# Chunked attention beside two gated layers: another layout of the values and the probabilities

## What was changed

From round 4 on the values of two chunks are loaded side by side as 128 keys (one load of 128 rows, where two loads of 64 rows filled every second block of a zeroed tile), and stand as the stationary operand in blocks of 128x64, one for each pair of chunks and head. The probabilities are the moving operand with 128 columns, and are padded: `probs_t` has a zero half for the keys of the other chunk, and ScalarE fills the rest with four copies out of PSUM instead of one. The mixes of the rounds from 16 on go into bank 3 instead of the bank of the scores. In a unit the mix comes after the product `one` instead of before it, and ScalarE's and VectorE's orders change around it. The place of `probs_t` had been used to prepare weights, so three other buffers prepare the first 12 operands where two prepared 16; and the first sum of the inputs of the next pass, which lies over `probs_t`, is made a unit later.

```diff
@@ -37,7 +37,7 @@
 PIECES_1 = 18
 PIECES = 34
 
-MADE_0 = 16
+MADE_0 = 12
 MADE_1 = 4 * PIECES_1
 MADE = MADE_1 + 7 * (PIECES - PIECES_1)
 
@@ -185,7 +185,9 @@
         out_chain2 = over(chain_at + 6 * N, "out_chain2", [P, 2, N])
         prep_b = over(chain_at + 8 * N, "prep_b", [P, U])
         x_raw = over(x_at, "x_raw", [P, 5, 2, N])
-        stage_c = over(x_at + 8 * N, "stage_c", [P, U])
+        probs_t = over(x_at + 8 * N, "probs_t", [P, GROUP, 2, CH])
+        prep_x1 = over(x_at + 2 * N, "prep_x1", [P, U])
+        prep_x3 = over(x_at + 6 * N, "prep_x3", [P, U])
         x_tile = over(split_at, "x_tile", [P, 2, 2, KT, N], F32R)
         x2_tile = over(split_at, "x2_tile", [P, KT, N])
         prep_early = over(split_at + KT * N, "prep_early", [P, 3, U])
@@ -195,7 +197,7 @@
         g_hi = over(temp_at + N, "g_hi", [P, 2, N], F32R)
         g_lo = over(temp_at + 3 * N, "g_lo", [P, 2, N], F32R)
         g_full = over(temp_at + 3 * N, "g_full", [P, 2, N])
-        prep_temp = over(temp_at + 5 * N, "prep_temp", [P, U])
+        stage_c = over(temp_at + 5 * N, "stage_c", [P, U])
         probs = over(temp_at + 7 * N, "probs", [P, N])
         hg = over(temp_at, "hg", [P, 2, N])
         hg12 = over(temp_at + 2 * N, "hg12", [P, N])
@@ -232,6 +234,9 @@
         out_ps = [bank(3), bank(4), bank(5), bank(7)]
         out_x, out_y, out_z = banks[:, 0:2, 0:N], banks[:, 6:8, 0:N], banks[:, 3:5, 0:N]
 
+        def mix_ps(a):
+            return att_ps if a < 2 * NR + 8 else bank(3)
+
         def x_bank(p, u):
             return bank((0, 2, 1)[u % 3] if second(p) else (6, 7)[u % 2])
 
@@ -248,6 +254,7 @@
                 self.q = inputs[:, 0:N]
                 self.k = inputs[:, N:3 * N].rearrange("p (h c s) -> p h c s", h=2, s=CH)
                 self.v = inputs[:, 3 * N:5 * N]
+                self.v_pairs = inputs[:, 3 * N:4 * N]
                 self.inputs = inputs
 
         def early_in(r):
@@ -347,7 +355,7 @@
         def prep_buffer(at):
 
             if at < MADE_0:
-                return (stage_c, prep_temp)[at % 2][:, :], prep0_stored[at % 2], at // 2
+                return (stage_c, prep_x1, prep_x3)[at % 3][:, :], prep0_stored[at % 3], at // 3
             if at < MADE_1:
                 b, used = (at - MADE_0) % 3, (at - MADE_0) // 3
                 return prep_early[:, b, :], prep_stored[b], used
@@ -611,7 +619,8 @@
                 if NR <= a <= 2 * NR:
                     pe.wait_ge(x_lo_ready, a)
                 elif a > 2 * NR:
-                    pe.wait_ge(x_saved, a - 2 * NR)
+                    pe.wait_ge(x_saved, min(a - 2 * NR, 8))
+                    pe.wait_ge(shifted, a)
                 if a > 2 * NR + 7 and a % 8 == 0:
                     pe.wait_ge(y21_ready, (a - 2 * NR) // 8 - 1)
                 for c in range(GROUP):
@@ -623,15 +632,34 @@
             def transpose_probs(a, way=USUAL):
                 pe.wait_ge(probs_ready, a + 1)
                 if a >= 2:
-                    pe.wait_ge(probs_t_copied, a - 1 if a < NR else a)
+                    pe.wait_ge(probs_t_copied, min(a - 1, NR))
+                if a > NR:
+                    pe.wait_ge(probs_turned, 4 * (a - NR))
                 for b in range(GROUP // 2):
                     last = pe.transpose(way.tr[:, b * P:(b + 1) * P], way.probs[:, b * P:(b + 1) * P], ident[:, :])
                 last.then_inc(probs_t_done, 1)
 
-            def mix(a, way=USUAL):
+            def mix(a):
+
+                p = max(a - 2 * NR, 0) // 8
+                pe.wait_ge(v_loaded, DMA * (a - EARLY + 2))
+                pe.wait_ge(turned_zeroed, 2 * (p + 1))
+                pe.wait_ge(probs_turned, 4 * (a - NR + 1))
+                if a > 2 * NR:
+                    pe.wait_ge(x_saved, a - 2 * NR)
+                if p > 1:
+                    pe.wait_ge(y12_ready, p - 1)
+                for bh in range(GROUP):
+                    h, b = bh % 2, bh // 2
+                    last = pe.matmul(mix_ps(a)[h * CH:(h + 1) * CH, b * P:(b + 1) * P],
+                                     USUAL.v_pairs[:, bh * CH:(bh + 1) * CH],
+                                     probs_t[:, bh, :, :].rearrange("p c s -> p (c s)"), start=True, stop=True)
+                last.then_inc(mixed_done, 1)
+
+            def first_mix(a, way):
 
                 if way is USUAL:
-                    pe.wait_ge(v_loaded, 2 * DMA * (a - EARLY + 1))
+                    pe.wait_ge(v_loaded, 2 * DMA)
                 else:
                     pe.wait_ge(early_v_loaded[a], 2 * DMA)
                 pe.wait_ge(probs_t_copied, a + 1)
@@ -882,10 +910,10 @@
                 first_unit(p, 2 if p == 0 else 0)
                 for u in range(1, n_units(p)):
                     attends = p + 1 < MLP1
+                    one, two, three, four, five = order(p)[0:5]
+                    unit(p, u, one)
                     if attends and 2 <= u <= 9:
                         mix(round_of(p + 1, u - 2))
-                    one, two, three, four, five = order(p)[0:5]
-                    unit(p, u, one)
                     if attends and u <= 8:
                         scores(round_of(p + 1, u - 1))
                     unit(p, u, two)
@@ -908,11 +936,14 @@
                 high = way.inputs[CH:P, 0:4 * N].rearrange("p (a n) -> p a n", a=2)[:, :, 0:N]
                 act.dma_start(high, q_k[a, CH:P, :].rearrange("p (a n) -> p a n", a=2)).then_inc(done, DMA)
 
-            def load_v(a, way=USUAL, done=v_loaded):
+            def load_v(a):
+                act.dma_start(USUAL.v_pairs, v[a - NR, :, :]).then_inc(v_loaded, DMA)
+
+            def load_first_v(a, way, done):
                 for h in range(2):
                     rows = slice(h * CH, (h + 1) * CH)
                     into = way.v[rows, :].rearrange("p (c h s) -> p h c s", h=2, s=CH)[:, h, :, :]
-                    act.dma_start(into, v[a, rows, :].rearrange("p (c s) -> p c s", s=CH)).then_inc(done, DMA)
+                    act.dma_start(into, v_first[a, rows, :].rearrange("p (c s) -> p c s", s=CH)).then_inc(done, DMA)
 
             def exponentiate(a, way=USUAL):
                 act.wait_ge(shifted, a + 1)
@@ -921,9 +952,19 @@
                     act.wait_ge(scores_done, a + 1)
                     load_qk(a + 1)
 
-            def copy_probs_t(a, way=USUAL):
+            def copy_probs_t(a, way):
                 act.wait_ge(probs_t_done, a + 1)
                 act.activation(way.probs, way.tr, ACT.Copy).then_inc(probs_t_copied, 1)
+
+            def turn(a):
+
+                act.wait_ge(probs_t_done, a + 1)
+                act.wait_ge(mixed_done, a)
+                for c in range(2):
+                    for h in (c, 1 - c):
+                        pairs = USUAL.tr[h * CH:(h + 1) * CH, :].rearrange("p (b c s) -> p b c s", c=2, s=CH)
+                        into = probs_t[c * CH:(c + 1) * CH, h:GROUP:2, c, :]
+                        act.activation(into, pairs[:, :, c, :], ACT.Copy).then_inc(probs_turned, 1)
 
             def make_x_hi(a, way=USUAL):
                 act.wait_ge(mixed_done, a + 1)
@@ -935,11 +976,14 @@
 
                 act.wait_ge(mixed_done, a + 1)
                 p, k = (a - 2 * NR) // 8, (a - 2 * NR) % 8
+                if p == 0 and k == 4:
+                    for b in (1, 2):
+                        act.wait_ge(prep0_stored[b], DMA * MADE_0 // 3)
                 r, hf = k // 2, k % 2
                 if p and k == 0:
                     act.wait_ge(combo_lo_ready, combos(p - 1, 6))
                 into = x_raw[:, r // 2:4:2, r % 2, hf * (N // 2):(hf + 1) * (N // 2)]
-                act.activation(into.rearrange("p h (c s) -> p h c s", s=HALF), by_chunk(USUAL.att), ACT.Copy)\
+                act.activation(into.rearrange("p h (c s) -> p h c s", s=HALF), by_chunk(mix_ps(a)), ACT.Copy)\
                    .then_inc(x_saved, 1)
                 if a < n_rounds - 1:
                     load_v(a + 1)
@@ -1171,24 +1215,25 @@
                 for u in range(12):
                     if u:
                         copy_chain(p, u - 1, 3)
-                    if attends and 2 <= u <= 9:
-                        save_x(round_of(p + 1, u - 2))
                     if u % 2:
                         tanh1(p, u - 1)
                     if p or u:
                         copy_chain(p, u, 1)
+                    if attends and 2 <= u <= 9:
+                        save_x(round_of(p + 1, u - 2))
                     if attends and 1 <= u <= 8:
                         exponentiate(round_of(p + 1, u - 1))
                     if u % 2:
                         tanh21(p, u - 1)
                     copy_chain(p, u, 2)
-                    if attends and 1 <= u <= 8:
-                        copy_probs_t(round_of(p + 1, u - 1))
                     if u % 2:
                         tanh12(p, u - 1)
-                    if u in (9, 11):
-                        split_part(p, (u - 9) // 2)
+                    if attends and 1 <= u <= 8:
```

(59 more changed lines are left out.)

## The program it belongs to

```python
scores = scale * np.matmul(q_c, k_c.transpose(0, 1, 2, 4, 3))   # 64 x 64 in a chunk
scores = scores - np.max(scores, axis=-1, keepdims=True)
attn = np.exp(scores)
attn = attn / (np.sum(attn, axis=-1, keepdims=True) + 1e-09)
out = np.matmul(attn, v_c)
# layer 1: d_ff 1536
gate = 1.0 / (1.0 + np.exp(-(x @ w_gate)))
x = gate * (x @ w_val) @ w_out
# layer 2: d_ff 2048
h = x @ w_in
g = np.where(h >= 1, h, np.where(h <= -1, 0.0, (h + 1) ** 2 / 4.0))
return g @ w_out
```

## The kernel as it stood

| | before |
|---|---|
| median of 3 runs | 1730.12 us (1730.03 to 1737.3) |
| time of the profiled execution | 1732.66 us |
| its span | 1730.8 us |
| PE busy | 1670.3 us (97%) |
| VectorE (DVE) busy | 1099.5 us (64%) |
| ScalarE (ACT) busy | 787.4 us (45%) |
| GpSimd (POOL) busy | 433.7 us (25%) |
| DMA queue q10 (ScalarE's loads) | 51264 packets, 29.90 MB, 6.9% |
| in the chain that ended last | PE 64%, DMA 11% (tile_in<-v_dram 6%), DVE 3% |

### Profiler output for the unedited kernel

One profiled execution on the slowest core, in us unless ns is written; L12 is line 12 of the kernel. 1 busy time (PEld: TensorE's weight loads), 2 busy tenths in 40 slices (PEclk: granted clock), 3 DMA queues, 4 the chain that ended last, 5 costly groups with the idle time before them and its releaser, 6 DMA issues.

```text
span 1730.8 us, 27038 instructions
## 1 busy us (share of the span) xinstructions
PE 1670.3 (97%) x9972; PEld 1629.7 (94%) x9972; DVE 1099.5 (64%) x1603; ACT 787.4 (45%) x1257; POOL 433.7 (25%) x582
## 2 busy tenths in 40 slices
PE   7999999899999999999999999999999999999999
PEld 6999988898989899989999899999999999999999
DVE  5443455574667558555844758858768579588585
ACT  2222243353344334433532457556566465575563
POOL 7867435602350345044324400000000000000000
PEclk9999999999999999999999999999999999999999
DMA  7799789989998998898899888777777778788775
GB/s 184 237 282 296 266 256 309 320 297 289 315 319 274 305 313 305 289 303 291 296 309 331 321 286 303 271 273 296 266 268 291 252 275 287 243 301 285 243 285 177
DMA packets 185763, 489.38 MB, mean 283 GB/s; under 512 B 53280, under 2 KB 103968, under 8 KB 156576
## 3 DMA queue, kind: packets, MB, share of 16 engines
q1 hardware_dynamic: 134368, 457.76, 76.8%
q10 hardware_dynamic: 51264, 29.90, 6.9%
HBM read 406.32 MB, written 81.26 MB: 282 GB/s over the span
## 4 chain that ended last, share of the span: by engine, by line
PE 64%; DMA 11%; DVE 3%; issue 2%; ACT 1%; POOL 0%; ACTq 0%; SPq 0%; DVEq 0%; POOLq 0%
PE banks L786 10%; PE banks L788 10%; PE banks L787 10%; PE banks L764 10%; PE banks L766 10%; PE banks L765 10%; DMA tile_in<-v_dram 6%; DMA out_dram<-y 2%; PE banks L639 2%; DMA w_out_split<-prep_a 1%; DMA ring<-w_in_split 1%; DVE split_lo L1456 1%; PE banks L620 1%; DMA x_scratch<-y 0%; DMA w_out_split<-prep_b 0%
## 5 line engine op out<-in xcount | busy, mean ns | idle before, releaser
L764 PE MATMUL banks<-combo_hi,ring 128*128 128x384 f32 x1512 | 519.6, 344 | 15.8 <-ACT chain L1006 10.2
L766 PE MATMUL banks<-combo_hi,ring 128*128 128x384 f32 x1512 | 508.5, 336 | 0.0
L765 PE MATMUL banks<-combo_lo,ring 128*128 128x384 f32 x1512 | 508.2, 336 | 0.0
L786 PE MATMUL banks<-split_hi,ring 128*128 128x384 f32 x1092 | 366.7, 336 | 11.3 <-DVE split_lo L1456 9.0
L788 PE MATMUL banks<-split_hi,ring 128*128 128x384 f32 x1092 | 365.7, 335 | 0.0
L787 PE MATMUL banks<-split_lo,ring 128*128 128x384 f32 x1092 | 365.5, 335 | 0.0
L764 PEld LDWEIGHTS banks<-combo_hi,ring 128*128 128x128 f32 x1512 | 285.7, 189 | 27.9 <-ACT chain L1006 12.1
L765 PEld LDWEIGHTS banks<-combo_lo,ring 128*128 128x128 f32 x1512 | 286.2, 189 | 0.0
L766 PEld LDWEIGHTS banks<-combo_hi,ring 128*128 128x128 f32 x1512 | 285.8, 189 | 0.0
L1006 ACT ACTIVATE chain<-banks 128x384 f32<-128x384 f32 x324 | 156.2, 487 | 247.0 <-PE banks L766 241.9
L1456 DVE TENSOR_TENSOR split_lo<-g,split_hi 128x768 fp32r<-128x768 f32 x234 | 228.6, 981 | 41.5 <-ACT split_hi L1083 40.1
(11 more groups left out here) (113 smaller groups left out, 2165.2 us busy)
## 6 DMA issues: line engine op xcount, KB each, us to landing
ring<-w_out_split SPq DMA_DIRECT2D x119, 1024.0 KB, 5.7
ring<-w_in_split SPq DMA_DIRECT2D x108, 1024.0 KB, 6.0
ring<-w_in_split SPq DMA_DIRECT2D x108, 768.0 KB, 7.1
ring<-w_out_split SPq DMA_DIRECT2D x35, 512.0 KB, 5.0
raw<-pieces_dram SPq DMA_DIRECT2D x136, 128.0 KB, 5.7
tile_in<-q_k_dram ACTq DMA_DIRECT2D x90, 192.0 KB, 5.3
w_in_split<-weights SPq DMA_DIRECT2D x36, 256.0 KB, 4.0
x_raw<-x_scratch SPq DMA_DIRECT2D x6, 1536.0 KB, 9.4
```

What stands on the lines that cost most here:

```text
L764: pe.matmul(ps, w_lo, hi, start=first and k == 0, stop=False, skip_group_check=more)
L765: pe.matmul(ps, w_hi, lo, start=False, stop=False, skip_group_check=more)
L766: last = pe.matmul(ps, w_hi, hi, start=False, stop=k == 1, skip_group_check=more)
L786: pe.matmul(ps[:, j, :], w_lo, hi, start=first and k == 0, stop=False, skip_group_check=more)
```

## On the chip

New time over old: 0.9881, so faster.

The changed kernel takes 1710.78 us (median of 4 runs, 1706.45 to 1718.55) beside 1730.8 us for the kernel before, timed beside it: a ratio of 0.9881, 95% interval 0.9838 to 0.9924, or about 20 us less. The profiled execution took 1711.06 us with a span of 1709.3 us, at a granted clock of 0.995 beside 0.993 before.

A forecast was written before the change was run, and what follows sets the result against it. The prediction took TensorE, busy for 97% of the span, to bound the kernel. It summed 15 + 14 - 5 - 3 = 21 us saved, with a little more for the ring's loads, to 1707 us, range 1692 to 1722.

The forecast's parts named there:

- The mix costs what the scores cost, about 1.05 us, and 44 rounds save 15 us.: TensorE's stream: a new mix holds TensorE about 1.05 us instead of 1.41; 44 rounds save some 15 us.
- The wait for the values ends, 14 us back.: TensorE before mixes: it idled 16.4 us, 15.8 of it for the load of v; 14 us expected back.
- One load of long rows in place of two of short ones.: Load of v: one of long rows replaces two of short ones; with the later mix, 14 us comes back.
- The four copies cost 5 us in waits.: ScalarE: four copies take 1.25 us, 0.75 more than one; mixes may wait 0.35 us in about 16 rounds, 5 us.
- The later sums on VectorE cost 3 us.: VectorE ahead of each output phase: later sums may cost 1 us in each of four passes; the total counts 3.
- More room for the ring's loads.: The ring's loads: fewer small packets crowd them, saving a little more; no size given.
- The strongest way to not being faster: Every unit: late copies and sums delay mixes and chain copies 1 us a round, values still late; 45 us back, near 1745.

## Afterwards

### Why the prediction was right

The prediction was 1707 us, 1692 to 1722, from a sum of 15 us (a narrower mix) + 14 (the end of the wait for the values) - 5 (waits for ScalarE's four copies) - 3 (later sums on VectorE) = 21 us saved; the kernel took 1710.78 us, 20 less than before. Its two main mechanisms are there, but that the total came so near is partly luck: it left out a gain of 7 us and the new waits for q and k, for the ring and in the first stage.

**Main cause.** The weights of each mix became 128x64 in place of 128x128, which takes 0.35 us from TensorE's stream in each of 44 rounds (1.26 to 0.91 us where nothing is waited for, 15.4 us in all). With nothing else changed, narrow weights made the kernel before 11.2 us faster (1719.12 beside 1730.31; it leaves out one head of each pair). With the wide ones put into the changed kernel it took 1721.85 us, 11 more by the medians (6 by the ratios to before, whose intervals overlap), with the mix at 1.26 us again in the first stage; its runs (1718.3 to 1722.75) lie clear of those of a kernel timed with it that had narrow weights and the old load (1711.66 to 1717.37). The other 9 us of the 20 come from the later place of the mix and the new load of the values, less what the four copies cost: with both put back, and narrow weights and four copies kept, the kernel took 1728.25 us, only 0.2% less than before. No run took the own PSUM bank of the mix or the new preparation buffers alone.

- *The mix costs what the scores cost, about 1.05 us, and 44 rounds save 15 us.* Right. A mix alone took 0.91 us without waits, beside 0.90 for the scores. What the prediction did not have is that the two now stand side by side, which takes 1.56 us instead of 0.91 + 0.90: 7.0 us over 28 rounds. With wide weights in the same place it was 2.24. The Trainium skill ("TensorE: Matmul & The Clock Gate", section "LDWEIGHTS (loading the stationary operand)") says that a weight load takes time by its columns and not by its rows, and its formula gives an estimate of 107 ns for 128 columns and 53 for 64. This case agrees: twelve wide loads took 1.41 us, 118 ns each, and twelve narrow ones 0.66, 55 ns each.

- *The wait for the values ends, 14 us back.* That wait ended as forecast, from 15.8 to 0.3 us, but the size was too high, because the prediction put nothing for the next load: the scores now waited 11.8 us for q and k. Counted in the slots of mixes and scores in the units, all waits for loads fell from 24.3 to 16.0 us, 8.3 back. Three long waits for the values also had a granted clock of 0.50 behind them, for 13.6 us in all, which by an estimate from these rows lost 6.8 us, in part outside the slots; one such stretch of 3.4 us stands behind a wait for q and k after the change. Why the wait ended can be read from a round in the units. The values have from their issue to the next mix to land, and a pair of short-piece loads is complete only when the second, issued some 0.6 us behind the first, has landed (us, from the traces):

| kernel | a round without waits for loads | first issue behind the mix's start | time left | all landed: median, longest | wait for v |
|---|---|---|---|---|---|
| before | 10.0 | 1.6 | 8.4 | 8.8, 11.2 | 15.8 |
| before, narrow weights alone | 9.7 | 0.95 | 8.7 | 9.1, 12.0 | 20.7 |
| changed, short load and early place put back | 10.3 | 0.9 | 9.4 | 8.6, 10.8 | 9.5 |
| changed, short-piece load put back | 9.3 to 9.6 | 0.9 | 8.4 to 8.7 | 8.1, 10.5 | 6.5 |
| changed, early place put back | 10.3 | 0.9 | 9.4 | 6.9, 9.7 | 2.2 |
| changed, wide weights put back | 10.0 to 10.4 | 1.6 | 8.4 to 8.8 | 6.7, 8.9 | 0.3 |
| changed | 9.3 to 9.6 | 0.9 | 8.4 to 8.7 | 7.4, 8.8 | 0.3 |

  The time left hardly differs between before and after. What ended the wait is that the values are complete 1.4 us sooner in the median and 2.4 in the slowest round. One load alone took as long in the median (7.1 and 7.3 us), but there is no second behind it, and its slowest was shorter in every kernel with the new load (8.8 to 9.7 us) than in every one with the old (9.9 to 11.4). Before and after, min/median/max over the units:

```profile
DMA to landing us min/median/max: 3.8/7.1/10.6
...
DMA to landing us min/median/max: 3.4/7.3/8.8
```

  The q and k load is issued about 2.1 to 2.6 us after the scores began in both kernels, but a round without waits is now 9.3 to 9.6 us long instead of 10.0, and one that waited for the values was 11.2 before (580.08 to 591.24). One wait had hidden another: with wide weights put back, rounds of 10.0 to 10.4 us, the wait for q and k was 0.4 us.

- *One load of long rows in place of two of short ones.* As a cause of that wait's end, right: with the mix in either place the new load ends most of it (9.5 to 2.2 us in the early one, 6.5 to 0.3 in the late one). In time the two changes cover for each other. With the mix late, the short-piece load made no difference to the ratio that could be seen (0.9879 beside 0.9881). With the mix in the early place it did: 1728.25 us with it and 1720.86 without, 0.9980 beside 0.9911, with intervals apart. The Trainium skill ("DMA: Bandwidth & Descriptors", section "Specifications") puts the least size for full DMA rate at 512 bytes, and the old pieces have 256. Here the new rows took less from the DMA engines, but little: the queue, which also carries q and k, has 6.0% of them for the same bytes instead of 6.9%.

- *The four copies cost 5 us in waits.* In the units the mechanism was right, every other round, and the size near: 16 of the 32 mixes came 0.26 us later, 4.2 us in all, which the trace puts down to the copies in four rounds and to "issue" in twelve. One copy took 324 ns, where 310 was forecast, and four took 1.36 us from start to end. What hides them is the product between: with the mix ahead of it again its slot went from 0.91 to 1.54 us and the kernel took 1720.86 us. The prediction put nothing for the first stage, where the order was not changed so: its twelve mixes took 14.0 us, where 12 x 0.91 would be 10.9 and the kernel before took 15.8, so that 1.8 us were saved there instead of 4.2.

- *The later sums on VectorE cost 3 us.* They did not: TensorE's wait for the split of the output phases fell from 9.0 to 5.4 us. (Four passes at the 1 us each that was said would have been 4.)

- *More room for the ring's loads.* Wrong in sign. The waits for the ring rose from 5.4 to 15.4 us: from 0 to 6.1 in the passes with attention, and from 5.4 to 9.3 behind them. The weights' loads are the same 457.8 MB in a shorter time, and the DMA engines were 91% busy in the attention passes both before (320 to 830 us) and after (315 to 808 us). That a part of what the shorter rounds give is paid there is likely, but no run here shows it or says how much, since the q and k load issued earlier gave a time too scattered to read.

The strongest way to not being faster, that copies and chains wait 1 us a round and the values still come late, came true only in part, with the mix in its early place and the old load, and cost less than the 45 us put on it: 1728.25 us. Its 1745 us also reckons with the 14 us for the values that it says would not come; without them the same sum gives about 1760.

### What to carry to other kernels

In this case a short matmul paid for its weights' columns and not for its moving columns: swapping the operands' roles so that half as many weight columns are loaded, and as many more columns move, paid here even with half of them zeros. A step that needs another engine's work (here four copies of 1.36 us) belongs one block later in the stream, and there it may come to stand beside another short step, which saved another 0.25 us a round. Look at when a load's last part lands, and at its slowest, not at its median. Three of the longest waits here had a stretch at half the clock behind them, so their end gave back more than their idle time. Before you count the end of a wait as gain, see which load has the next least room in the shortened round; here it took back 11.8 us of matmul idle time where 15.8 had gone.

### What the runs showed of the hardware

Twelve loads of 128x64 float32 weights with 128 moving columns went by in 0.68 us from one group to the next (551.04 to 551.72). The same with 128x128 weights took 1.50 us (558.76 to 560.26), more than double, although between two product matmuls the difference was only 0.35 us a mix. Two narrow groups side by side took 1.56 us of the stream, where apart they took 0.91 + 0.90. The narrow mix cost 0.94 us with 64 moving columns and 0.91 with 128, so the columns cost nothing. A copy out of PSUM to 64 partitions showed no saving: its 324 ns for 64x192 lie 14 ns above the line through 487 ns for a copy of 128x384 out of PSUM and 841 for one of 128x768 from another tile. Waits of TensorE of 2.38, 2.57 and 2.06 us were followed by 6.8, 3.4 and 3.4 us at a granted clock of 0.50, in which product matmuls followed each other by 0.32 us instead of 0.17; behind one of 1.95 us (577.47) the clock stayed. One load of 128 long rows and two of 64 rows in short pieces, the same bytes, took 7.3 and 7.1 us to land in the median, each by itself, but 8.8 and 10.6 at the slowest.
